# The row thresholds of attention's steps 11 to 15: formed by GpSimd between its scalings instead of by VectorE

**Profile.** How to read it: one execution, slowest core, us unless ns; L and a number is a source line. 1 busy time by engine, 2 the same in 40 slices (tenths; PEclk the granted TensorE clock), 3 DMA queues, 4 the chain that set the end, 5 groups by cost and what they waited for, 6 DMA issues and landing times.

```text
span 1164.0 us, 18640 instructions
## 1 busy us (share of the span) xinstructions
PE 1121.6 (96%) x6572; PEld 988.4 (85%) x6572; DVE 782.5 (67%) x1660; ACT 551.5 (47%) x1024; POOL 246.3 (21%) x294
## 2 busy tenths in 40 slices
PE   5899999998999999999999999999999999999997
PEld 4777777775689899999999999889989999999996
DVE  6788888889778786555665456877866446644542
ACT  5788888786754434422243223644344222442222
POOL 4788887888400000000000000000000000000000
PEclk9999999999999999999999999999999999999999
DMA  5455447471396566735556552676566654565431
GB/s 132 130 130 123 116 116 185 99 143 42 111 351 257 191 259 252 298 146 221 200 199 243 192 208 80 238 289 245 223 247 252 223 211 154 199 227 198 162 128 54
DMA packets 80268, 217.40 MB, mean 187 GB/s; under 512 B 28480, under 2 KB 42816, under 8 KB 70976
## 3 DMA queue, kind: packets, MB, share of 16 engines
q1 hardware_dynamic: 77520, 215.80, 54.1%
q10 hardware_dynamic: 2672, 0.60, 0.3%
HBM read 149.33 MB, written 58.21 MB: 178 GB/s over the span
## 4 chain that ended last, share of the span: by engine, by line
PE 84%; DVE 8%; issue 3%; ACT 2%; POOL 1%; DMA 0%; SPq 0%; DVEq 0%; POOLq 0%
PE psum L739 14%; PE psum L741 14%; PE psum L740 14%; PE psum L635 6%; PE psum L664 6%; PE psum L688 5%; PE psum L800 4%; PE psum L801 4%; PE psum L798 4%; PE psum L784 4%; PE psum L785 4%; PE psum L786 4%; DVE probs L1222 2%; DVE h_raw L1303 1%; ACT probs_t L919 1%
## 5 line engine op out<-in xcount | busy, mean ns | idle before, releaser
L739 PE MATMUL psum<-xs,w_ring 128*128 128x384 f32 x1008 | 341.6, 339 | 6.3 <-DVE two_sum L1303 4.0
L741 PE MATMUL psum<-xs,w_ring 128*128 128x384 f32 x1008 | 338.8, 336 | 0.0
L740 PE MATMUL psum<-xs,w_ring 128*128 128x384 f32 x1008 | 338.4, 336 | 0.0
L739 PEld LDWEIGHTS psum<-xs,w_ring 128*128 128x128 f32 x1008 | 189.2, 188 | 18.5 <-DVE two_sum L1303 7.3
L740 PEld LDWEIGHTS psum<-xs,w_ring 128*128 128x128 f32 x1008 | 189.4, 188 | 5.2
L741 PEld LDWEIGHTS psum<-xs,w_ring 128*128 128x128 f32 x1008 | 189.5, 188 | 0.0
L1059 ACT ACTIVATE h_hi<-h_raw 128x384 fp32r<-128x384 f32 x144 | 75.6, 525 | 215.1 <-DVE h_raw L1334 130.3
L635 PE MATMUL psum<-k_stack,q_stack 128*128 128x288 f32 (+2 forms) x672 | 122.4, 323 | 18.3 <-DVE probs L1222 9.3
L1207 DVE TENSOR_REDUCE neg_max<-psum 128x1 f32<-128x576 f32 x144 | 108.3, 752 | 28.3 <-PE psum L635 26.8
L919 ACT ACTIVATE probs_t<-psum 128x512 f32<-128x512 f32 (+1 forms) x176 | 100.1, 569 | 52.4 <-PE psum L664 51.1
L1222 DVE SCALAR_TENSOR_TENSOR probs<-psum,thresh,probs 128x576 f32<-128x576 f32 x144 | 117.0, 813 | 11.7 <-ACT probs L909 10.6
(11 more groups left out here) (102 smaller groups left out, 1693.6 us busy)
## 6 DMA issues: line engine op xcount, KB each, us to landing
w_ring<-w_parts SPq DMA_DIRECT2D x48, 1792.0 KB, 7.4
w_parts<-w_ring SPq DMA_DIRECT2D x24, 1792.0 KB, 8.3
wo_raw<-wo SPq DMA_DIRECT2D x36, 512.0 KB, 8.7
q_stack<-q_split SPq DMA_DIRECT2D x60, 144.0 KB, 2.5
k_raw<-kT SPq DMA_DIRECT2D x28, 288.0 KB, 4.6
w_raw<-wg SPq DMA_DIRECT2D x12, 512.0 KB, 4.6
w_raw<-wv SPq DMA_DIRECT2D x12, 512.0 KB, 4.3
y<-stage SPq DMA_DIRECT2D x3, 1536.0 KB, 6.2
```

Of the source, the lines that this page charges most:

```text
L739: pe.matmul(dst, w_hi, x_hi, start=(fresh and k == 0), stop=False, skip_group_check=True)
L740: pe.matmul(dst, w_hi, x_lo, start=False, stop=False, skip_group_check=True)
L741: mm = pe.matmul(dst, w_lo, x_hi, start=False, stop=(k == 1), skip_group_check=True)
```

**Starting point.**

| what | value |
|---|---|
| time, median of 3 (lowest to highest) | 1164.49 us (1163.93 to 1164.54) |
| the profiled execution: its own time, its span | 1165.88 us, 1164.0 us |
| granted TensorE clock, mean | 0.998 of full speed |
| busy, TensorE matmul | 1121.6 us (96%) |
| busy, VectorE | 782.5 us (67%) |
| busy, ScalarE | 551.5 us (47%) |
| busy, GpSimd | 246.3 us (21%), all of it in the first 303 us |
| VectorE, 250 to 282 us of the span | 30.42 of 32 us |
| GpSimd, 250 to 282 us of the span | 26.21 of 32 us |
| TensorE, 250 to 282 us of the span | 27.96 of 32 us |

**Computes.**

```python
def _attn_ref(q, k, v, tau):                       # 4 batches, 8 heads, 576 rows, head size 64
    scores = scale * np.matmul(q, k.transpose(0, 1, 3, 2))
    thresh = np.max(scores, axis=-1, keepdims=True) - tau
    scores = np.where(scores >= thresh, scores, -1000000000.0)
    scores = scores - np.max(scores, axis=-1, keepdims=True)
    attn = np.exp(scores)
    attn = attn / (np.sum(attn, axis=-1, keepdims=True) + 1e-09)
    return np.matmul(attn, v)

# x: the heads side by side, 2304 tokens of 512
# first feed-forward: x / rms * rms_g, then g = xn @ w_gate, val = xn @ w_val, (silu(g) * val) @ w_out
# second feed-forward: the same without the norm
```

**Patch.** In steps 11 to 15 the threshold of each tile is formed by the same operation on GpSimd. Threshold 0 stands ahead of batch 1, thresholds 1 and 2 inside it, 3 behind it, 4 and 5 behind `split_pair` (in step 15, which has no such split, 4 stands inside `part_lo`), and 6, 7 and 8 inside batch 0. All else keeps its place.

```diff
+POOL_THRESH = tuple(range(LOAD_AT + 1, PAIRS))
 # VectorE
-                    if has(at, 0):
+                    if has(at, 0) and at not in POOL_THRESH:
                         row_thresh(s, par, t)
 # GpSimd
-            def normalise(s, par, batch):
+            def row_thresh(s, par, t):
+                i = par * TILES + t
+                pool.wait_ge(s_max, TILES * s + t + 1)
+                pool.tensor_scalar(thresh[:, i:i + 1], neg_max[:, i:i + 1], -1.0, tau_col[:, 0:1],
+                                   ALU.mult, ALU.subtract).then_inc(s_thresh, 1)
+
+            def normalise(s, par, batch, between=()):
                 inverse(s, par, batch)
                 pool.wait_ge(s_inv, 2 * s + batch + 1)
                 hold(pool)
+                if between:
+                    row_thresh(*between[0])
                 for t in range(*((0, TL + 1) if batch == 0 else (TL + 1, TILES))):
+                    if between and t in (2, TL):
+                        row_thresh(*between[t // 2])
+                    if between and t == TL + 3:
+                        row_thresh(*between[1])
...
             def part_lo(half, s, par):
                 for i in range(2):
                     part = slice(3 + 2 * i, 5 + 2 * i)
+                    if i == 0:
+                        row_thresh(s, par, 4)
...
             def step(s, par, half, at):
+                here = at in POOL_THRESH
+                if here:
+                    row_thresh(s, par, 0)
                 if has(at, 1):
-                    normalise(s - 1, 1 - par, 1)
+                    normalise(s - 1, 1 - par, 1, tuple((s, par, t) for t in (1, 2)) if here else ())
+                if here:
+                    row_thresh(s, par, 3)
                 if at == PAIRS - 1:
-                    part_lo(0)
+                    part_lo(0, s, par)
                 if has(at, -1):
                     split_pair(s, 1 - par, at)
                 if at == SUMS_AT:
                     power(0)
+                if here and at < PAIRS - 1:
+                    row_thresh(s, par, 4)
+                if here:
+                    row_thresh(s, par, 5)
                 if has(at, 0):
-                    normalise(s, par, 0)
+                    normalise(s, par, 0, tuple((s, par, t) for t in (6, 7, 8)) if here else ())
```

More of the change, by code:

```diff
@@ L1626, in part_sums, with part_lo @@
                 pool.tensor_tensor(s4, a12, s2, ALU.subtract).then_inc(s_w_sum, 1)
-            def part_lo(half):
+            def part_lo(half, s, par):
                 n = part_number(half)
```

**Effect.** New time over old: 1.0081, so slower.

| | before | after |
|---|---|---|
| median (lowest to highest), 4 executions each | 1164.51 us (1163.93 to 1165.07) | 1177.01 us (1174.27 to 1178.19) |
| span of the profiled execution | 1164.0 us | 1176.0 us |
| VectorE busy | 782.5 us | 775.0 us |
| GpSimd busy | 246.3 us | 258.9 us |

The change makes the kernel slower: 12.5 us by the medians. The ratio after over before is given as 1.0081 with a 95% interval of 1.0055 to 1.0107, which is 9.4 us, between 6.4 and 12.5. The medians give 1.0107, the upper end of it. So the direction is clear, and the size is known to some 3 us to either side. VectorE lost 7.5 us of work, GpSimd gained 12.6 us.

A forecast was written before the change was run, and what follows sets the result against it. It took TensorE as the limit in steps 12 and 13, VectorE in 14 and 15, and after the change a VectorE-GpSimd loop; 2.2 + 1.8 - 1.6 = 2.4 us slower, so 1166.9 us, range 1163.2 to 1170.5.

The forecast's parts named there:

- both its halves: Steps 11 to 13: losses of 2.2 and 1.8 us; steps 14 and 15: a gain of 1.6 us.
- VectorE would gain little: Nine operations fewer save at most 1.2 us a step, only where VectorE is the limit; 1.6 us counted, steps 14 and 15.
- an operation costs GpSimd 0.28 us: Each of nine added GpSimd operations a step takes 0.20 us, about 0.28 us with its gap.
- threshold 4 would be ready near 250.7 us: Step 13 on GpSimd: the split ends at 249.6, and with four thresholds by then number 4 is ready near 250.7.
- mask 4 would come 2.3 us late: Step 13 on VectorE: the mask of tile 4, started at 248.41 before, comes some 2.3 us late behind threshold 4.
- the loop behind it: VectorE waits for threshold 4, GpSimd for mask 4 before scaling tiles 0 to 4: about 18.4 us a step.
- The 1.5 to 2 us put down for steps 12 and 13 together: Further loss by the end of step 13, beyond 2 us put down by the start of step 12.
- The thresholds of step 15 come in time: Step 15: GpSimd's thresholds are ready when needed; no loss put down for them.
- the wait for threshold 4: Step 14 also waits for GpSimd's threshold 4, so 1.6 us of about 2.3 us counted for steps 14 and 15.
- The rival named in the prediction: Late mask hidden behind TensorE's waits, VectorE's gain in steps 14 and 15 whole: 1162 us; faster by over 0.2% given 0.15.

**Why the prediction was wrong.**

The forecast was 1166.9 us, 2.4 us slower, range 1163.2 to 1170.5. The direction was right, the size was missed by a factor of five by the medians (four by the ratio).

The main cause of the 12.5 us is that threshold 4 stands at its latest point on GpSimd, behind the split of the next pair: its mask waited 1.7 to 3.0 us for it in steps 11 to 14, and the rest of the step hangs on that mask. With threshold 4 alone given back to VectorE the kernel took 1168.2 us instead of 1177.0. With the same nine thresholds on GpSimd but the fourth ahead of the split's largest operation it took 1170.6 us. The second cause is the added work itself: GpSimd had some 2 us of room in a step and was given 2.6 us.

The five steps, which became 10.8 us longer, give the shares. With the nine operations on GpSimd but read by nobody, and a store that stood beside a slow load in that kernel issued later, they were 4.8 us longer; with threshold 4 earlier 5.1 us, and with it on VectorE 3.6 us. So about 6 us are the late threshold and about 5 us the added work. The median of the kernel whose thresholds nobody read, 1172.8 us, would give the work more; but some 3 us of it stand in the feed-forward products, which were longer in every kernel with the unread tile and in no other.

The sum of the prediction fails in both its halves. It put steps 11 to 13 at 4.0 us longer (2 us in its text, 2.2 in its sum, and 1.8); they became 8.0 us longer. It put steps 14 and 15 at 1.6 us shorter; they became 2.8 us longer. The other 1.2 us of the two profiled spans lie outside these steps.

Point by point:

- That VectorE would gain little was right, and still too much. The prediction took 1.6 us for steps 14 and 15. With the thresholds formed by nobody the kernel took 1163.9 us, and those two steps were 0.4 us shorter in sum. The 0.13 us an operation are real on VectorE's timeline. But 1.2 us of them became waits for exponentials and scores, and 0.6 us went into operations with two inputs in SBUF, which stretch beside GpSimd, to 2.98 us for one that takes 0.61 us alone.
- That an operation costs GpSimd 0.28 us was right (0.29 us). That threshold 4 would be ready near 250.7 us, 10.5 us behind the inversion at 240.23, was right as well: 247.86 to 258.38 us in step 13, 10.5 us. That mask 4 would come 2.3 us late was right, it waited 2.37 us.
- The step that failed in steps 11 to 13 is the loop behind it, said to be one of VectorE and GpSimd, "about 18.4 us a step by my estimate (19 to 20 in steps 11 and 12)". Measured: 19.5 us in step 13, 21.8 and 21.3 us in steps 11 and 12. The estimate leaves 7.9 us from threshold 4 to the next inversion, and GpSimd's own work fits in that: in step 13 its last scaling ended 7.7 us behind threshold 4 (266.07), and the next step's threshold 0 takes 0.3 us. But there it waited 0.5 us for the next step's first maximum and 0.5 us for the mask of tile 8, since in the trace the loop closes over TensorE. Behind the late masks 4 and 5 come the scores of tiles 7 and 8, then in TensorE's fixed order the transposes and products of the step before, then the first scores of the next step; VectorE takes their maximum ahead of the mask of tile 8, and only that mask releases GpSimd. That is 9.0 us from threshold 4 to the next inversion (258.38 to 267.38 us) instead of 7.9. It was 9.0 us in step 12 too, and 11.0 us in step 11, where TensorE's clock fell. The 1.5 to 2 us put down for steps 12 and 13 together became 5.2 us. The estimate's own lengths against those of before give 1.8 to 2.8 us, so part of this was lost between the estimate and the sum.
- "The thresholds of step 15 come in time" was wrong. Mask 5 waited 0.85 us for its threshold, the next three 0.2 to 0.3 us each, and the step grew by 1.7 us. In step 14 the wait for threshold 4, which the prediction names and yet counts as leaving a gain, was 2.2 us, and the step grew by 1.2 us. That step's time is now GpSimd's and no longer VectorE's: behind mask 4 GpSimd works almost without a gap from 279.97 us to the next inversion at 290.76, so less work on VectorE cannot shorten it. With the change in steps 14 and 15 alone the two were 2.3 us longer.
- TensorE's clock was left out. In steps 11 and 14 of the profile after, TensorE's granted clock fell to half. The windows of 1 us show it around the first fall (columns: stretch, length, busy us and instructions of PE, PEld, DVE, ACT and POOL, granted clock, DMA share, GB/s):

```profile
216.00:217.00 1.00, 0.53 (x4) 0.53 (x4) 1.00 (x4) 0.38 (x1) 0.33 (x1) 1.00 0.68 143
217.00:218.00 1.00, 0.27 (x3) 0.03 (x1) 1.00 (x2) 0.41 (x1) 0.87 (x1) 1.00 1.03 277
218.00:219.00 1.00, 0.66 (x5) 0.66 (x6) 1.00 (x4) 0.33 (x1) 0.79 (x3) 1.00 0.97 306
219.00:220.00 1.00, 1.00 (x8) 0.67 (x7) 1.00 (x2) 0.00 (x0) 1.00 (x3) 0.52 1.03 240
220.00:221.00 1.00, 1.00 (x6) 0.52 (x8) 0.83 (x3) 0.99 (x2) 1.00 (x3) 0.50 0.28 53
```

TensorE was 27 to 66% busy for three microseconds and then worked at 0.50 of full speed, 1.2 GHz instead of 2.4, up to 222.5 us, and once more from about 280.5 to 287.3 us, behind the wait for threshold 4 of step 14. The group of eight products then takes 2.12 us instead of 1.12 us in the chain. The price of the first fall is 1.6 us: from the scores of tile 8 to the end of the next step's first scores the chain took 6.5 us in step 11 and 4.9 us in step 13, at full clock. In step 14 it hardly shows, since the run with threshold 4 inside the split, at full clock there, still had 22.8 us against 23.4 us. Falls of 3 to 4 us, one to three of them, stand in the profiles of four of the other kernels as well. No run changed the clock alone, so this share is read, not tested. The Trainium skill, in TensorE: Matmul & The Clock Gate, Part 1, says that idleness throttles the array to 1.2 GHz and activity releases it; the trace agrees in steps 11 and 14, with 0.50 granted behind TensorE's waits. In step 12, where mask 4 waited longest (2.95 us), the clock stayed full, and no run here shows what made the difference.

The rival named in the prediction, the late mask hidden behind what TensorE waits for anyway, did not happen: TensorE's busy time of 203 to 310 us fell from 98.1 to 92.5 us.

**What to carry to other kernels.**

Before moving small operations to a less busy engine, read that engine's waits, not its busy share. GpSimd was 82% busy in this stretch and had 2 us of room a step, less than the 2.6 us it was given to save 1 us elsewhere. Even without anybody waiting for it that work cost 4.8 us in five steps. Where an engine with a fixed order forms a value that another needs at once, the operation ahead of it decides: here one place, behind a split of 4.8 us or inside it, was worth 6 us. And when estimating a loop, follow it through every engine to the point where it releases the first one again. Last, when a test kernel adds a tile of its own, compare the parts that it does not touch as well: here they were 3 us longer, which the total alone would have put down to GpSimd.

**What the runs showed of the hardware that was not expected.**

- VectorE beside GpSimd: a VectorE operation with both inputs in SBUF (128x384, f32) took 0.61 us alone and up to 2.98 us while GpSimd subtracted 128x1152, while masks, which read one input from PSUM, stayed at 0.80 to 0.82 us. The Trainium skill, in GPSIMD Engine Reference, Specifications, says that GpSimd shares its SBUF interfaces with VectorE and contends with operations of two SBUF inputs; the trace agrees.
- A small store beside a slow load. In two of eight profiles the load of k_raw (two parts of 288 KB) took 10.1 and 11.0 us, where the other six show 4.2 to 7.7 us, with the store of 768 values of 4 bytes issued 1.2 and 2.9 us behind its first part. The store itself took 10.8 and 9.8 us, and 8.8 to 9.8 us in four profiles without so slow a load. With the store moved away in one of the two kernels the load took at most 6.3 us in the one profile taken. The kernel before issued the store 2.05 us behind the load and was spared in its profile, so the distance alone does not decide, and that the store is the cause is made likely, not shown. That single executions of the kernel before reached 1174.5 us beside a median of 1164.9 may be the same thing; no profile of such an execution was taken.
- The start of step 11 lay between 201.2 and 204.7 us in the eight profiles, although the same instructions run up to there. In the profile before a group of score products took 1.92 us at 30.05 us and 1.07 us at 38.20 us; in the profile after it still took 1.92 us at 39.04 us. So TensorE reached its full speed a few microseconds later in that execution, though the granted clock of the windows reads 1.00 in both. That is 1.9 of the 12.0 us between the two profiled spans and says nothing of the change.
- The same product takes longer in two kernels. The products of the feed-forward networks (128x384, f32) took 337 to 340 ns in the two kernels with one more tile of 128x18 values in SBUF and 336 to 339 ns in the other six, some 3.6 us over 3024 of them, with no wait to show for it. The cause is open.
